# The first batch's value sums on 32 array columns: a quarter of the values' columns in each, placed by three loads, with another drain order

### What does this kernel compute?

```python
B, H, S, D = 2, 8, 768, 64
block, window = 32, 16
k_sum = k.reshape(B, H, nb, block, D).max(axis=3)
v_sum = v.reshape(B, H, nb, block, D).mean(axis=3)
scores_l = scale * np.matmul(q, k.transpose(0, 1, 3, 2))      # kept where |i - j| < window
scores_s = scale * np.einsum('bhsd,bhnd->bhsn', q, k_sum) + np.log(block)
a = softmax(concatenate([masked scores_l, scores_s], -1))
x = a @ concatenate([v, v_sum], axis=2)                       # to (1536, 512)
x = (silu(x @ w_gate) * (x @ w_val)) @ w_out                  # d_ff 1536
h = x @ w_in                                                  # d_ff 2048
out = where(h >= 1, h, where(h <= -1, 0, (h + 1) ** 2 / 4)) @ w2_out
```

### What was edited?

The first batch's sums become 24 products: for each of the six chunks, four products of 128 columns, each with a selection of 32 columns and each into another group of 32 partitions of one bank. They all stand behind tile 3. VectorE copies the four groups side by side into partitions 96 and up of `v_sum`, after tile 3's mask. No slot is written by VectorE; three DMAs place the sums in slots 0 to 3, 4 to 7 and 8 to 11, and they are issued before the loads of value pairs 2 to 5, of query pair 5 and of the second weights. Value product 6 is made one tile sooner and 5 one tile later; VectorE's copy-outs go by a table of their own. In the drain the low part of B22 comes before that of T4, and ScalarE makes the second unit's `w_hi` parts before the high part of T4.

```diff
--- before.py
+++ after.py
@@ -70,9 +70,10 @@
 FIRST = TILES // 2
 SLOTS_T = 9
 
-VALUES_AT = {7: (0, 1), 8: (2, 3), 9: (4, 5), 11: (6, 7)}
-SUMS_WITH = {2: (0, 1), 3: (2, 3), 4: (4, 5)}
-SUMS_AT = ((2, 4), (4, 8), (8, TILES))
+VALUES_AT = {7: (0, 1), 8: (2, 3), 9: (4,), 10: (5, 6), 11: (7,)}
+COPY_WITH = {8: 0, 9: 1, 11: 2}
+SUMS_AT = ((0, 4), (4, 8), (8, TILES))
+QUARTER = DM // 4
 
 
 def phase_of(u):
@@ -251,7 +252,6 @@
         q_loaded = [sem(f"q_loaded{j}") for j in range(FIRST)]
         qk_loaded = [sem(f"qk_loaded{j}") for j in range(4)]
         v_first_loaded = [sem(f"v_first_loaded{j}") for j in range(FIRST)]
-        v_pair_sums = sem("v_pair_sums")
         v_first_sums = [sem(f"v_first_sums{j}") for j in range(len(SUMS_AT))]
         v_late_loaded = [sem(f"v_late_loaded{j}") for j in range(2)]
         v_late_sums = sem("v_late_sums")
@@ -347,7 +347,7 @@
             return 7 * k + 1 + (X_B11, X_B21, X_B22, X_T2, X_T1, X_T3, X_T4).index(m) if k == 0 else 7 * k + m + 1
 
         def x_count(k, m):
-            return 7 * k + m + 1
+            return {X_B22: 6, X_T4: 7}[m] if k == 0 and m in (X_B22, X_T4) else 7 * k + m + 1
 
         def t_count(k, i):
             return 4 * k + i + 1
@@ -466,17 +466,18 @@
             load_v(0)
             load_q(4)
             load_v(1)
-            load_q(5)
-            load_v(2)
-            load_w(1)
-            load_v(3)
             place_first_sums(0)
             place_first_sums(1)
             place_first_sums(2)
+            load_v(2)
+            load_q(5)
+            load_v(3)
+            load_w(1)
             load_v(4)
+            load_k_raw(1, 0)
             load_v(5)
-            for c in range(3):
-                load_k_raw(1, c)
+            load_k_raw(1, 1)
+            load_k_raw(1, 2)
             load_v_tok(1)
             sp.wait_ge(scores_done, LAST_A)
             load_w(2)
@@ -519,15 +520,18 @@
 
         @block.tensor
         def _(pe):
-            def first_value_sums(i):
-                if i == 0:
-                    pe.wait_ge(sel_ready, 1)
-                if i % 2 == 0:
-                    pe.wait_ge(v_tok_loaded[0][i // 2], 16)
-                c0 = SEL0 - WIN - i * (P // BLOCK)
-                last = nc.tensor.matmul(v_sum_ps[0][:], sel[:, c0:c0 + P], v_tok_a[:, i], start=i == 0, stop=i == VCH - 1)
-                if i == VCH - 1:
-                    last.then_inc(v_sum_done, 1)
+
+            def first_value_sums():
+                pe.wait_ge(sel_ready, 1)
+                for i in range(VCH):
+                    if i % 2 == 0:
+                        pe.wait_ge(v_tok_loaded[0][i // 2], 16)
+                    c0 = SEL0 - i * (P // BLOCK)
+                    for j in range(4):
+                        last = nc.tensor.matmul(v_sum_ps[0][BLOCK * j:BLOCK * j + BLOCK, 0:QUARTER], sel[:, c0:c0 + BLOCK],
+                                                v_tok_a[:, i, j * QUARTER:(j + 1) * QUARTER],
+                                                start=i == 0, stop=i == VCH - 1)
+                last.then_inc(v_sum_done, 1)
 
 
             def late_value_sums():
@@ -586,8 +590,6 @@
                 if s % 2 == 0:
                     pr = s // 2
                     pe.wait_ge(v_first_loaded[pr] if pr < FIRST else v_late_loaded[pr % 2], v_count(pr))
-                    if s == 0:
-                        pe.wait_ge(v_pair_sums, 1)
                     for j, (c0, _) in enumerate(SUMS_AT):
                         if s == c0:
                             pe.wait_ge(v_first_sums[j], 16)
@@ -787,8 +789,8 @@
                     first_transposes(s - 3)
                 for i in now[1:]:
                     first_values(i)
-                for i in SUMS_WITH.get(s, ()):
-                    first_value_sums(i)
+                if s == 3:
+                    first_value_sums()
             first_transposes(LAST_A - 3)
             first_values(8)
             first_transposes(LAST_A - 2)
@@ -940,7 +942,7 @@
                 k, r = phase_of(u)
                 if r < 2:
                     if k:
-                        act.wait_ge(x_lo_ready, x_count(k, X_B22))
+                        act.wait_ge(x_lo_ready, 7 * k + 7)
                     elif r:
                         act.wait_ge(attn_done, LAST_A)
                 elif is_val(u):
@@ -1078,13 +1080,13 @@
                         take_c21(u - 1)
                     u2_copy(u)
                     if late:
-                        if r == 0:
-                            x_part_hi(0, X_T4)
                         if r >= 2:
                             copy_trans(LAST_A + r - 1, quads(AT1))
                         if u < u1:
                             w_hi_b(u + 1)
                             w_hi_s(u + 1)
+                        if r == 0:
+                            x_part_hi(0, X_T4)
                         if r == 1:
                             copy_trans(LAST_A, quads(AT1))
                     if late and r:
@@ -1140,9 +1142,10 @@
 
             def place_v_sum():
                 dve.wait_ge(v_sum_done, 1)
-                nc.vector.tensor_copy(v_sum[WIN:], v_sum_ps[0][WIN:, :]).then_inc(v_sum_ready, 1)
-                nc.vector.tensor_copy(v_s[WIN:, 0:2], v_sum_ps[0][WIN:, :].unsqueeze(1).to_broadcast([P - WIN, 2, DM])
-                                      ).then_inc(v_pair_sums, 1)
+                for j in range(4):
+                    last = nc.vector.tensor_copy(v_sum[WIN:, j * QUARTER:(j + 1) * QUARTER],
+                                                 v_sum_ps[0][BLOCK * j:BLOCK * j + BLOCK, 0:QUARTER])
+                last.then_inc(v_sum_ready, 1)
 
             def mask_scores(s):
                 t = s % TILES
@@ -1305,12 +1308,12 @@
             nc.vector.memset(mask[:, 2 * MASKS - 2:, WIN - WINDOW:WIN], MASKED).then_inc(mask_ready, 1)
             dve.wait_ge(mask_ready, 1)
             for s in range(LAST_A):
-                if s - 1 in VALUES_AT:
-                    first_copy_out(VALUES_AT[s - 1][0] // 2)
+                if s in COPY_WITH:
+                    first_copy_out(COPY_WITH[s])
                 mask_scores(s)
                 if s >= 1:
                     inverses(s - 1)
-                if s == 4:
+                if s == 3:
                     place_v_sum()
                 elif s == 11:
                     key_maxima(1, 0)
@@ -1328,8 +1331,8 @@
             key_maxima(1, 2)
             x_part_lo(0, X_T3)
             x_sum(0, 3)
+            x_part_lo(0, X_B22)
             x_part_lo(0, X_T4)
-            x_part_lo(0, X_B22)
 
             for k in range(PHASES):
                 u1 = PH_U0[k] + PH_LEN[k] - 1
```

### What did one profiled run look like?

One profiled execution on the slowest core, in us unless ns is written; L12 is line 12 of the kernel. 1 busy time (PEld: TensorE's weight loads), 2 busy tenths in 40 slices (PEclk: granted clock), 3 DMA queues, 4 the chain that ended last, 5 costly groups with the idle time before them and its releaser, 6 DMA issues.

```text
span 603.2 us, 10590 instructions
## 1 busy us (share of the span) xinstructions
PE 582.3 (97%) x3924; PEld 539.0 (89%) x3924; DVE 454.1 (75%) x900; ACT 363.5 (60%) x734; POOL 82.4 (14%) x80
## 2 busy tenths in 40 slices
PE   4988999999999999999999999999999999999997
PEld 3666899999899999999999999998878899998886
DVE  5569887777486568888685668998998579979833
ACT  4796888888744456665545456665655456655522
POOL 3660322333300002222300000000000000000000
PEclk9999999999999999999999999999999999999999
DMA  9984642352122102223222112321111323012212
GB/s 331 239 310 130 160 145 85 122 160 76 48 71 69 36 35 71 71 71 122 88 62 62 52 36 70 122 89 53 53 53 52 141 70 123 2 36 74 66 53 104
DMA packets 31470, 57.50 MB, mean 95 GB/s; under 512 B 3196, under 2 KB 6012, under 8 KB 31420
## 3 DMA queue, kind: packets, MB, share of 16 engines
q1 hardware_dynamic: 31420, 56.83, 29.3%
HBM read 52.23 MB, written 3.15 MB: 92 GB/s over the span
## 4 chain that ended last, share of the span: by engine, by line
PE 85%; DVE 8%; ACT 3%; issue 2%; DMA 1%; POOLq 0%; POOL 0%; SPq 0%; DVEq 0%; ACTq 0%
PE ps L612 46%; PE ps L758 18%; PE ps L724 15%; PE ps L602 2%; PE ps L580 1%; DVE hid_lo L1267 1%; PE ps L528 1%; PE ps L559 1%; PE ps L573 1%; DVE x_lo L1200 1%; DMA k_raw<-k_t_dram 1%; DVE rel L1273 1%; DVE h L1276 1%; ACT prob_s L875 1%; DVE t_late L1193 1%
## 5 line engine op out<-in xcount | busy, mean ns | idle before, releaser
L612 PE MATMUL ps<-x_hi,w_hi 128*128 128x384 f32 x560 | 190.3, 340 | 3.8 <-DVE part L1244 1.3
L612 PE MATMUL ps<-x_lo,w_hi 128*128 128x384 f32 x560 | 187.5, 335 | 0.0
L612 PE MATMUL ps<-x_hi,w_lo 128*128 128x384 f32 x560 | 187.4, 335 | 0.0
L612 PEld LDWEIGHTS ps<-x_hi,w_hi 128*128 128x128 f32 x560 | 105.1, 188 | 8.6 <-issue 3.6
L612 PEld LDWEIGHTS ps<-x_hi,w_lo 128*128 128x128 f32 x560 | 105.2, 188 | 0.1
L612 PEld LDWEIGHTS ps<-x_lo,w_hi 128*128 128x128 f32 x560 | 105.1, 188 | 0.0
L995 ACT ACTIVATE wout_hi<-wout_raw 128x512 fp32r<-128x512 f32 x56 | 35.3, 631 | 95.1 <-PE ps L758 52.0
L758 PE MATMUL ps<-wout_hi,hid_hi 128*128 128x512 f32 x192 | 74.8, 390 | 0.8 <-DVE wout_lo L1261 0.8
L758 PE MATMUL ps<-wout_hi,hid_lo 128*128 128x512 f32 x192 | 75.2, 392 | 0.1
L758 PE MATMUL ps<-wout_lo,hid_hi 128*128 128x512 f32 x192 | 74.8, 390 | 0.0
L1261 DVE TENSOR_TENSOR wout_lo<-wout_raw,wout_hi 128x512 fp32r<-128x512 f32 x56 | 38.6, 689 | 42.2 <-ACT wout_hi L995 41.9
(11 more groups left out here) (123 smaller groups left out, 906.8 us busy)
## 6 DMA issues: line engine op xcount, KB each, us to landing
w_raw<-w_dram SPq DMA_DIRECT2D x80, 256.0 KB, 2.9
wout_raw<-w_dram SPq DMA_DIRECT2D x56, 256.0 KB, 2.6
out_dram<-y_out SPq DMA_DIRECT2D x12, 256.0 KB, 2.1
v_s<-v_rows_dram SPq DMA_DIRECT2D x6, 384.0 KB, 11.9
v_a<-v_rows_dram SPq DMA_DIRECT2D x6, 384.0 KB, 3.7
v_tok_a<-v_rows_dram SPq DMA_DIRECT2D x3, 512.0 KB, 7.7
k_raw_b<-k_t_dram SPq DMA_DIRECT2D x3, 512.0 KB, 8.2
v_tok_b<-v_rows_dram SPq DMA_DIRECT2D x3, 512.0 KB, 10.7
```

What stands on the lines that cost most here:

```text
L612: last = nc.tensor.matmul(dst, lhs, rhs, start=start and kk == 0 and i == 0, stop=kk == 1 and i == 2, skip_group_check=not start)
```

### How long did it take before?

| | |
|---|---|
| median of 3 runs | 605.43 us (604.85 to 607.74) |
| profiled execution, its own time | 605.03 us |
| its span | 603.2 us |
| TensorE matmul busy | 582.3 us, 97% |
| VectorE busy | 454.1 us, 75% |
| ScalarE busy | 363.5 us, 60% |
| GpSimd busy | 82.4 us, 14% |
| DMA | 57.50 MB, mean 95 GB/s |
| granted clock | 1.00 |

### What did the forecast say?

With TensorE 97% busy, the prediction took a chain of waits through several engines to bound the first batch's attention. Batch end 4.2 + drain 0.8 - loads 0.5 = 4.5 us saved: 600.9 us, range 599.0 to 603.6.

### Did it help?

The kernel needs nearly the same time, 0.36% less.

| | before | after |
|---|---|---|
| median | 606.24 us (15 runs, 603.92 to 608.99) | 604.62 us (15 runs, 602.85 to 606.67) |
| ratio, 95% interval | | 0.9964 (0.9949 to 0.998) |
| profiled execution, its span | 603.2 us | 602.6 us |
| mean granted clock of that execution | 1.000 | 0.994 |
| TensorE matmul busy | 582.3 us | 578.6 us |

By the ratio the kernel became faster by 0.36%, about 2.2 us of 606; the two medians are 1.6 us apart. That is half or less of the 4.5 us forecast, and 604.62 us lies above the range of 599.0 to 603.6.

What follows compares the result with a forecast made beforehand.

Steps and rivals of the forecast that it cites:

- the drain: In the drain, the 0.95 us split of B22 moves from ahead of the weight splits to where VectorE waits: 0.8 us.
- ScalarE's pace of 2.13 us a tile: First batch, seven tiles' exponentials from 25.20 to 40.13 us: tiles ahead can't run faster, so part of the saving is lost.
- the cost of the sums: First batch's value sums, 8.38 us in chain with VectorE's copy: the new block takes 1.5 us, gross saving 5.4 to 6.9.
- the slow early rate: First batch's sums: if they meet the rate that made the first old pair 3.71 us, they take up to 3 us.
- the copy as pure saving: VectorE's 1.22 us copy after the old sums, holding up the next tile's mask, was counted within the 8.38 us in chain.
- 4.2 us at the end of the batch: First batch's attention: fourth tile's exponentials start about 1.6 us sooner, the two after gain more; 4.2 us at the end.
- 0.5 us for the later loads: Two value pairs, a query pair and a weight pair queue behind the sums: a charge of 0.5 us.
- The rival for a slower kernel: Held load queue brings second weights or second batch's value rows late; GpSimd and TensorE stall 8 us: 609 us, chance 0.05.

### Why was the prediction wrong: the direction held, half the size was lost at TensorE's code borders?

**The forecast.** It said: sums on 32 columns take 1.5 us instead of 8.4 us of chain, ScalarE's pace of 2.13 us a tile gives part back, 4.2 us remain at the end of the batch, the drain adds 0.8, later loads take 0.5; together 4.5 us and 600.9 us. Measured: 0.36% faster (interval 0.2 to 0.5%), about 2.2 us, with medians of 606.24 and 604.62 us.

**Right: the cost of the sums.** The forecast put them at 1.5 us, and up to 3 at the slow early rate. They took 1.52 us, and in the tiles around them the lead grew to 3.89 us: tile 5's exponentials began at 21.00 us instead of 24.89. The low figure is partly luck of the execution: the same products took 2.69 and 2.79 us in the profiles of two runs that changed only later loads, where the clock rose at 18.13 and 18.79 us instead of 12.78.

**Wrong, but small: the copy as pure saving.** The forecast counted VectorE's 1.22 us copy as gone and charged nothing for the new one. Four copies took its place and held tile 4's mask from 16.78 to 18.00 us (1.20 us of copying); before, two copies held tile 5's from 22.05 to 23.92 us. So the change saved about 0.65 us here.

**Right: the drain.** With the drain order alone put into the kernel before, the part from the late sums to TensorE's last wait took 14.51 us, as in the changed kernel, instead of 15.38: 0.87 us for 0.8 forecast.

**Wrong: 4.2 us at the end of the batch.** This is the step that failed. It let the tiles run at ScalarE's pace to the end, and took TensorE's instructions to be always at hand. In the profiles the lead was 3.89 us at tile 5 and 3.90 at tile 8, 3.04 us after tile 11's exponentials, and -0.31 us after the last value products. Most of it was lost where TensorE waited for no engine and no data, and in the rows at the low clock behind such a gap. The first gap took 1.43 us (with 1.06 us at the same row number before), and the lead at tile 9 was 2.90 us. The second took 3.33 us at tile 9's transposes, 2.65 of it between two rows of one group (the rest, 0.69, is ScalarE's copy), and in it the granted clock fell from 1.00 to 0.50 for 6.83 us, so that transposes of a tile took 1.05 us instead of 0.59.

**The main cause.** TensorE waited for its code. The code comes in packets of 16 KB, 256 instructions. In all nine profiles, from 20 us to the batch's end, every gap of over 0.5 us that no engine and no data explain stands at TensorE's row 961 or 1217 (1217 - 961 = 256), whatever instruction is there; there are twelve, and in each the first row follows the end of a code packet by 1.2 to 1.5 us. From border 961 to border 1217 the kernel before took 7.2 us, and its packet was there. The changed kernel came to the second border 5.9 us after the first, while the DMA engines were full (share 1.04 from 28 to 38 us); its packet ended 7.1 us after the first border (5.1 us before the change), and TensorE went on after 8.55 us. When 120 instructions were put ahead of the first scores, the gap moved to other instructions at the same row number and was 3.04 us. When the data traffic was taken out of the stretch and every TensorE instruction left where it was, the packet ended 2.8 us after the first border, the passage took 5.9 us, the gap fell to the 0.69 us that ScalarE's copy explains, and the clock stayed at 1.00; 5 of its 10 runs had a mean clock of 1.0, and none of the changed kernel's 27. So it is the code fetch, late beside data loads, that took most of the forecast lead in the profiles. Its price in the time isn't measured.

**Why 2.2 us were left although the profiles differ by 0.6.** The kernel before seems to lose at a border too, in most of its executions. Beside the experiments its mean granted clock was 0.999 or 1.0 in 19 of 67 runs (median 605.4 us), and below that in the others (607.8 us). Its profile, from which the forecast was worked out, is one of the cheap ones: in the run with only the drain changed, the same code stood 2.64 us where that profile shows 1.06, the clock fell for 6.83 us, and the late sums started 3.98 us later. The changed kernel had a mean clock of 0.994 to 0.997 in all 27 runs. That the forecast kept half its size is luck in this part: it hadn't counted these losses of the kernel before.

**Charged to the wrong wait: 0.5 us for the later loads.** The second weights kept GpSimd for 0.59 us and the keys VectorE for 0.70 us, about as charged, but neither wait is in the chain that ended last. What wasn't charged is the code packet: with the DMA engines full both before (share 1.00 from 28 to 38 us) and after (1.04), it ended 5.0 and 5.1 us after border 961 in the two profiles with the old sums and loads, and 6.5 to 7.1 us after it in the five with the new loads and none left out. Which of the moved loads does that isn't shown. They can't simply go back: with the loads in their old order, the first value products waited 7.98 us for the sums, and the kernel took 609.45 us.

**The other side.** The rival for a slower kernel was a queue so late that GpSimd and TensorE stall for 8 us. The load queue cost GpSimd 0.59 us. What came late was code, on a queue of its own, and it held TensorE for some 3 us; the kernel didn't become slower.

**Open.** What the border at tile 9 costs in the median isn't proven. Without the data traffic, the kernel at a mean clock of 1.0 took 602.7 us, beside 604.4 us for such runs of the kernel before: 1.7 us, not 4.5, but it waited 0.54 + 0.72 us for value rows held back, and in its profile the sums took 2.79 us. Twelve longer sum products moved it into a wait for ScalarE; they ran 1.0 to 2.3 us longer and the kernel took 605.05 us, ratio 0.9958 (0.9941 to 0.9975), beside 0.9961 (0.9943 to 0.9979) for the changed kernel. That fits a price of 1 to 2 us. When TensorE asks for a packet isn't in the trace, so how much of the lateness is queueing isn't known: with the loads in their old order the packet ended 3.0 us after border 961 under a DMA share of 1.03, and later in the changed kernel one began 4.1 us after its border with the DMA engines idle (97 to 101 us, share 0.00). Nor is it known why the DMA engines moved 266 GB/s at full share from 28 to 38 us after, and 338 GB/s before.

### What carries over to other kernels?

Where a TensorE stage is made of many short instructions, count them: when 256 of them pass faster than a code packet arrives beside the data loads (here 5.9 us against 7.1 us, and 1.5 us more until the first row), TensorE stands, and the profile calls it "issue". Lighter traffic just there, or a border put where the engine waits anyway, took the gap away here; that either shortens the time isn't shown. Before a forecast is built on one profile of before, see whether the other executions have its mean clock; here the profiled one, 605.03 us, was 1.2 us below the median of 15, and at a mean clock that most executions didn't have.

### What did the runs show of the hardware?

- At the same instruction the code gap varied from execution to execution: row 961 had 1.06 us in the kernel before and 2.64 us with only its drain changed, which comes later in the code; row 1217 of the changed kernel had 3.33 and 2.54 us.
- After a gap, the first row ran 1.2 to 1.5 us after the code packet's end, in twelve gaps of nine profiles (36.76 to 38.23 us, 28.21 to 29.69 and 33.59 to 34.83 among them).
- The rise of the clock at the start isn't at a fixed time: 12.68 to 12.99 us in three profiles of kernels with the same first 24 sum products, 18.13 and 18.79 us in two others, and these products took 1.52 us in the former and 2.69 and 2.79 us in the latter.
- The clock of 0.50 came while TensorE stood or up to 1.7 us after it went on, and lasted 3.41, 6.83 or 10.24 us. The Trainium skill ("TensorE: Matmul & The Clock Gate", section "Part 1: The HAM clock gate (the "warmup" mystery)") names these two levels, 1.2 and 2.4 GHz, and ties them to how busy TensorE has been; the traces agree, with 0.50 only at the start, at the end and after gaps of 1.5 us or more.
- 240 waits on a semaphore that is long set (120 instructions) moved the first scores from 8.81 to 14.88 us, although TensorE had been idle until 8.81 us there: from 1.81 us on the 120 ran 0.11 us apart, and weren't free even in idle time.
